# Two small VectorE operations fewer in the routers of an attention kernel with two expert layers

### What does this kernel compute?

```python
h = mab(I, x); x = mab(x, h)              # s = scale*q@kv.T; a = exp(s - max); a /= a.sum + 1e-9
# first expert layer
xn = x / (norm(x) + 1e-6); en = emb / (norm(emb) + 1e-6)
logits = xn @ en.T / tau                  # the argmax is the expert, the softmax's value there the gate
p = exp(logits - logits.max); p /= p.sum + 1e-9
x = p[expert] * (relu(x @ w1[e]) @ w2[e])
# second expert layer
logits = x @ w_gate + modality_bias[modality_id]
p = exp(logits - logits.max); p /= p.sum + 1e-9
out = p[expert] * (relu(x @ w1[e]) @ w2[e])
```

### What was edited?

The denominators of the points' softmax (sum of exponentials + 1e-9) are written to a third row of the gates' tile `gs`, so that the reciprocal of the gate sums (125 x 8 before, 125 x 12 after) covers them; `inverse` with its own reciprocal is gone. That row is written one step ahead of the reciprocal that reads it, and `sums` now waits for the reciprocal that still reads the old content. In `norm` the multiplication by tau is gone; 1/tau is computed once in the setup, and `first_logits` multiplies by it in the same instruction that multiplies by the reciprocal of the norm (a tensor_tensor before, a scalar_tensor_tensor after).

```diff
@@ setup @@
+        taur = sb("taur", [P, 1])
...
-        gs = sb("gs", [TQ, 2, 2, TJ])
+        gs = sb("gs", [TQ, 2, 3, TJ])
...
-        CJ, CF, CG = 11, 2, 5
+        CJ, CF, CG = 10, 2, 5
...
+            done(nc.gpsimd.memset(gs[:, :, :, :], 1.0))
...
@@ -755,6 +757,7 @@
 
             def expert_squares():
                 v.wait_ge(s["consts_loaded"], 16 * 4)
+                nc.vector.reciprocal(taur[:, :], taub[:, :])
                 link(nc.vector.tensor_tensor(enq[:, :], en[:, :], en[:, :], ALU.mult))
                 link(nc.vector.tensor_reduce(ens[:, :], enq[:, :], X, ALU.add))
 
@@ -918,15 +921,11 @@
 
                 def sums():
                     v.wait_ge(s["chunk_exp"], p + 1)
+                    if l1 or l2:
+                        seen("gate_steps")
                     tell(nc.vector.tensor_reduce(st[:, 0, :], ex[:, :, :], X, ALU.add), "router_steps")
                     seen("router_steps")
-                    tell(nc.vector.tensor_scalar(st[:, 1, :], st[:, 0, :], 1e-9, None, ALU.add), "router_steps")
-
-                def inverse():
-                    seen("router_steps")
-                    if l1 or l2:
-                        seen("gate_steps")
-                    nc.vector.reciprocal(st[:, 6, :], st[:, 1, :])
+                    tell(nc.vector.tensor_scalar(gs[:, 0, 2, :], st[:, 0, :], 1e-9, None, ALU.add), "router_steps")
 
                 def second_logits():
                     v.wait_ge(s["logits_done"], J + 1)
@@ -945,21 +944,19 @@
                 def norm():
 
                     v.wait_ge(s["norm_ready"], p + 2)
-                    tell(nc.vector.scalar_tensor_tensor(st[:, 3, :], st[:, 1, :], 1e-6 * S_H, st[:, 2, :], ALU.mult,
+                    seen("router_steps")
+                    tell(nc.vector.scalar_tensor_tensor(st[:, 3, :], gs[:, 0, 2, :], 1e-6 * S_H, st[:, 2, :], ALU.mult,
                                                         ALU.add), "router_steps")
                     seen("router_steps")
-                    tell(nc.vector.tensor_scalar(st[:, 4, :], st[:, 3, :], taub[0:TQ, 0:1], None, ALU.mult),
-                         "router_steps")
-                    seen("router_steps")
-                    tell(nc.vector.reciprocal(st[:, 5, :], st[:, 4, :]), "router_steps")
+                    tell(nc.vector.reciprocal(st[:, 5, :], st[:, 3, :]), "router_steps")
 
                 def first_logits():
                     hold(v, "logits_done", J + 1)
                     seen("router_steps")
-                    tell(nc.vector.tensor_tensor(LG[:, 0, :, :],
-                                                 SM[0:TQ, 128:128 + TJ * NE].rearrange("q (j e) -> q j e", e=NE),
-                                                 st[:, 5, :].unsqueeze(2).to_broadcast([TQ, TJ, NE]), ALU.mult),
-                         "router_steps")
+                    tell(nc.vector.scalar_tensor_tensor(
+                        LG[:, 0, :, :], SM[0:TQ, 128:128 + TJ * NE].rearrange("q (j e) -> q j e", e=NE),
+                        taur[0:TQ, 0:1], st[:, 5, :].unsqueeze(2).to_broadcast([TQ, TJ, NE]), ALU.mult, ALU.mult),
+                        "router_steps")
 
                 def differences():
                     seen("router_steps")
@@ -989,9 +986,9 @@
 
                 def gate_sums():
                     v.wait_ge(s["logit_exp"], c + 3)
-                    tell(nc.vector.tensor_reduce(gs[:, 0, :, :], lex[:, :, :, :], X, ALU.add), "gate_steps")
+                    tell(nc.vector.tensor_reduce(gs[:, 0, 0:2, :], lex[:, :, :, :], X, ALU.add), "gate_steps")
                     seen("gate_steps")
-                    tell(nc.vector.tensor_scalar(gs[:, 0, :, :], gs[:, 0, :, :], 1e-9, None, ALU.add), "gate_steps")
+                    tell(nc.vector.tensor_scalar(gs[:, 0, 0:2, :], gs[:, 0, 0:2, :], 1e-9, None, ALU.add), "gate_steps")
 
                 def gates():
                     seen("gate_steps")
@@ -1007,7 +1004,7 @@
                         skip(1, "gate_steps")
                     if l1:
                         seen("gate_steps")
-                        tell(nc.vector.tensor_tensor(c1[:, now], gs[:, 1, 0, :], st[:, 6, :], ALU.mult), "gate_steps")
+                        tell(nc.vector.tensor_tensor(c1[:, now], gs[:, 1, 0, :], gs[:, 1, 2, :], ALU.mult), "gate_steps")
                     else:
                         skip(1, "gate_steps")
 
@@ -1049,9 +1046,9 @@
                     0: when(ry, ylo),
                     1: when(l1 or l2, gate_sums),
                     2: when(l1 or l2, gates) + when(rx, sums) + when(joint and not rx, lambda: skip(2)),
-                    3: when(l1 or l2, factors) + when(rx, inverse),
+                    3: when(l1 or l2, factors),
                     4: when(ry, second_logits) + when(joint and not ry, lambda: skip(2)),
-                    5: when(rx, norm) + when(joint and not rx, lambda: skip(4)),
+                    5: when(rx, norm) + when(joint and not rx, lambda: skip(3)),
                     6: when(rx, first_logits) + when(joint, differences),
                     7: when(joint, ranks),
                     8: when(xq, score_max),
```

### Where does the old version spend its time?

How to read it: one execution, slowest core, us unless ns; L and a number is a source line. 1 busy time by engine, 2 the same in 40 slices (tenths; PEclk the granted TensorE clock), 3 DMA queues, 4 the chain that set the end, 5 groups by cost and what they waited for, 6 DMA issues and landing times.

```text
span 1102.8 us, 27898 instructions
## 1 busy us (share of the span) xinstructions
PE 987.3 (90%) x6367; PEld 498.8 (45%) x6367; DVE 760.5 (69%) x2224; ACT 666.7 (60%) x1614; POOL 248.8 (23%) x461
## 2 busy tenths in 40 slices
PE   5566473789999999999999999999999999999887
PEld 4445231345444444444444444444454444444433
DVE  3545575657778687777777787777777777877654
ACT  3434163456666666766666666666666666667553
POOL 2759911211111111111111111111111111111100
PEclk9868786789999999999999999999999999999999
DMA  9999372101111101010111111010101111010000
GB/s 194 301 282 297 124 244 67 31 21 28 38 33 28 42 23 47 23 47 24 40 30 37 34 26 44 23 47 23 44 26 38 32 30 41 23 47 23 16 23 21
DMA packets 75163, 70.71 MB, mean 64 GB/s; under 512 B 33370, under 2 KB 61570, under 8 KB 75118
## 3 DMA queue, kind: packets, MB, share of 16 engines
q1 hardware_dynamic: 75118, 70.14, 23.8%
HBM read 40.55 MB, written 23.55 MB: 58 GB/s over the span
## 4 chain that ended last, share of the span: by engine, by line
PE 81%; DMA 8%; POOL 4%; issue 2%; DVE 2%; ACT 1%; SPq 1%; ACTq 0%; DVEq 0%; POOLq 0%
PE y L1273 43%; PE up L1296 22%; PE up L1286 7%; DMA GW<-in_x 3%; DMA wraw<-in_moe_w 2%; PE y L1350 2%; POOL wraw L472 2%; PE TB L1312 1%; DMA x_turned<-GW 1%; POOL W1B L476 1%; PE TB L1336 1%; PE SM L1324 1%; PE up L1212 1%; PE SM L1344 1%; DMA ind<-in_inducing 1%
## 5 line engine op out<-in xcount | busy, mean ns | idle before, releaser
L856 DVE SCALAR_TENSOR_TENSOR hlo<-up,hhi 128x500 f16<-128x500 f32 x736 | 494.0, 672 | 171.5 <-ACT hhi L594 168.7
L594 ACT ACTIVATE hhi<-up 128x500 f16<-128x500 f32 x736 | 424.5, 583 | 170.6 <-PE up L1296 84.6
L1296 PE MATMUL up<-ytb,W1B 128*128 (+1 forms) x1104 | 276.4, 381 | 11.9 <-issue 11.3
L1273 PE MATMUL y<-hhi,W2A 128*128 128x500 f16 x736 | 218.5, 379 | 10.4 <-DVE hlo L856 5.5
L1273 PE MATMUL y<-hhi,GW 128*128 128x500 f16 x736 | 215.4, 374 | 0.4 <-DVE hlo L856 0.4
L1296 PEld LDWEIGHTS up<-ytb,W1B 128*128 x1104 | 108.7, 99 | 149.0 <-issue 40.3
L1286 PE MATMUL up<-E4T,GW 128*128 (+1 forms) x368 | 139.4, 382 | 0.0
L1273 PE MATMUL y<-hlo,W2A 128*128 128x500 f16 x368 | 138.7, 377 | 0.0
L1273 PE MATMUL y<-hlo,GW 128*128 128x500 f16 x368 | 137.5, 374 | 0.0
L1273 PEld LDWEIGHTS y<-hhi,W2A 128*128 x736 | 68.2, 98 | 92.9 <-issue 46.2
L514 POOL TENSOR_TENSOR st<-ss,root 125x4 f32<-125x4 f32 x46 | 46.9, 1019 | 236.4 <-ACT TB L620 236.4
(11 more groups left out here) (165 smaller groups left out, 1066.0 us busy)
## 6 DMA issues: line engine op xcount, KB each, us to landing
wraw<-in_moe_w SPq DMA_DIRECT2D x24, 512.0 KB, 4.7
xth<-x_turned SPq DMA_DIRECT2D x46, 250.0 KB, 2.6
out<-yout SPq DMA_DIRECT2D x46, 250.0 KB
x_turned<-GW SPq DMA_DIRECT2D x10, 1000.0 KB, 13.4
GW<-in_x SPq DMA_DIRECT2D x10, 960.0 KB
W1B<-in_moe_w SPq DMA_DIRECT2D x8, 512.0 KB, 11.9
x_turned<-GW SPq DMA_DIRECT2D x2, 750.0 KB, 9.7
GW<-in_x SPq DMA_DIRECT2D x2, 720.0 KB
```

Source lines behind the costliest of these rows:

```text
L594: nc.scalar.activation(hhi[:, (u % UP) * CT:(u % UP + 1) * CT], ups[u % UP][:, 0:CT], ACT.Relu).then_inc(s["hi_done"], 1)
L856: nc.vector.scalar_tensor_tensor(hlo[:, o:o + CT], ups[u % UP][:, 0:CT], 0.0, hhi[:, o:o + CT], ALU.max, ALU.subtract).then_inc(s["lo_done ...
L1273: ins = mm(y[:, 0:CT], W[:, bass.ds(woff + (fb * 2 * C + o), C)], h[:, k * CT:(k + 1) * CT], start=opens and fb == 0 and n == 0, stop=fb = ...
L1296: ins = mm(ups[k][:, 0:CT], W1B[:, bass.ds(woff + (wl * F + fb * P), P)], ytb[:, bass.ds(yoff + yl * CW, CT)], start=n == 0, stop=n == 2)
```

### How fast was the old version?

| What | Value |
|---|---|
| median of three executions | 1101.46 us |
| the profiled execution, its own time | 1104.6 us |
| its span in the profile | 1102.8 us |
| TensorE busy (matmuls) | 987.3 us, 90% |
| VectorE busy | 760.5 us, 69% |
| ScalarE busy | 666.7 us, 60% |
| share of the chain that ended last: TensorE | 81% |
| the same chain: VectorE | 2% |
| VectorE's hlo (L856) | 736 times, 672 ns each |
| granted TensorE clock of the execution | 0.954 |

### Did it help?

Run time went down by 0.65%.

| | before | after |
|---|---|---|
| median of ten executions | 1101.53 us | 1094.07 us |
| lowest and highest | 1098.09 to 1104.83 us | 1088.02 to 1099.16 us |
| span of the profiled execution | 1102.8 us | 1094.3 us |
| one step of the loop (start to start) | 18.996 us | 18.873 us |
| unit 8's first matmul behind the start ahead of it | 0.49 us | 0.37 us |

The ratio after to before is 0.9935, with a 95% interval of 0.9912 to 0.9958: the kernel is faster, by 4.6 to 9.7 us of 1101.53. A step is the distance of two rows of twelve matmuls that open a step: (1005.79 - 245.96) / 40 us before, (1000.23 - 245.31) / 40 us after.

A forecast was written before the change was run, and what follows sets the result against it. The prediction took TensorE to bound the main loop, with a pause at unit 8 each step; 0.26 us less and 0.07 us more netted 0.19 us, times 43 steps 8.2 us, giving 1093.2 us, range 1089.5 to 1098.5 us.

The forecast's parts named there:

- The pause at unit 8 sets the step: Main loop, each step: TensorE stands still about 0.28 us at unit 8's W2A matmul, waiting for VectorE's late hlo.
- The product with tau takes 0.26 us out of the stretch, the first logits give 0.07 us back for their factor from a tile: VectorE's stretch from TensorE's second router product to unit 8's hlo: net 0.19 us less per step, 8.2 us over 43 steps.
- The idle time swallows the other half: Removed reciprocal and new wait of the sums stand ahead of VectorE's idle 0.86 us, which swallows either sign of their effect.
- The sum: Forecast total: 43 steps x 0.19 = 8.2 us gained, with nothing counted for the removed reciprocal and the sums' new wait.
- The way to the other side: Shared-reciprocal wait and slower first product delay a hlo ahead of unit 8: 0.1 us per step, 1105 us; slower given 0.04.

### Why the prediction landed close, and which step of it failed

**The main cause.** The kernel became faster, 1094.07 us against 1101.53 us (ratio 0.9935, 0.9912 to 0.9958), because the product with tau left a stretch of VectorE's work that ends with hlo of unit 8. (hlo is the 128 x 500 operation of VectorE that TensorE's next products read; a step of the loop has 16 such units, 0 to 15.) TensorE waits for this hlo in every step. With the tau half of the change alone a step fell from 18.996 to 18.792 us and the kernel took 1090.52 us against 1101.71 us. With the shared reciprocal alone a step rose to 19.070 us and the kernel took 1105.85 us. The whole change has both, 18.873 us.

**The pause at unit 8 sets the step: right.** It was forecast that TensorE stood still there for 0.28 us in each step, waiting for hlo, though VectorE has 2% of the chain of waits and is busy for 69% of the time. In all six kernels the step moved with the start of unit 8's matmul: 0.58, 0.49, 0.37, 0.36, 0.28 and 0.28 us behind the matmul ahead for steps of 19.070, 18.996, 18.873, 18.869, 18.792 and 18.779 us.

**The product with tau takes 0.26 us out of the stretch, the first logits give 0.07 us back for their factor from a tile: right.** The way from the norm's sum to the next hlo became 0.27 us shorter and the first logits' 0.06 us longer (242 ns for 181 ns). The net of 0.19 us stood against 0.204 us with the tau half alone.

**The idle time swallows the other half: this step failed.** It was said that the reciprocal that is gone and the new wait of the sums stand ahead of VectorE's idle 0.86 us and so cost nothing. The operations do. What they left behind does not: the logits that end the idle time wait for two things, TensorE's product and the gate steps. (The gate steps are a count of the gates' operations done, on a semaphore.) In the kernel before, this second wait was over at 707.6 us, 1.4 us ahead of the product's arrival, next to the reciprocal that is gone, which waited for the same value. After the change VectorE's sequencer has a register operation of 40 ns at the product's arrival, ahead of the instruction that works out the address of the logits' operand. The logits started 0.69 us behind the product's start in place of 0.60 us. With the wait for the gate steps put ahead of the idle time, and the rest of the change as it is, they started at 0.60 us again and a step took 18.779 us. The wider reciprocal and the later sums were still in that kernel, so they are not the cause. Its steps show this and its time does not: its median was 1094.16 us, no shorter than 1094.07 us, where 3.5 us less were expected, and why is open. With the two waits only swapped nothing was won (0.68 us, 18.869 us), since the wait for the product then became an instruction of its own, 21 ns, ahead of the address instruction of 71 ns. The Trainium skill, "Advanced Engine Details and Errata", section "Sequencer Loop", says that control instructions are executed by the sequencer's own code while instructions for the engine are pushed into a queue. The trace agrees that such instructions take time of their own in the sequencer (40 ns the register operation, 21 ns the wait, 71 ns the address): with one of 21 or 40 ns more between the product and the logits, the logits came 0.08 to 0.09 us later.

**The sum: the other half was put at nothing.** Alone it cost 0.074 us per step. Of the 43 x 0.19 = 8.2 us in the sum only 43 x 0.123 = 5.3 us came from the steps. The time of 1094.07 us was still within 1 us of the forecast of 1093.2 us, and that closeness is in part luck: the medians differ by 7.5 us, 2.2 us more than the steps give. In the two profiled executions 2.8 us came from places behind the loop that the forecast did not have, 1.1 us of shorter idle time and 1.7 us of a clock that did not fall; whether they are in the medians is not shown. The measured difference, 4.6 to 9.7 us, is too wide to tell 5.3 from 8.2 us; the steps tell them apart.

**The way to the other side** was that the new wait for the shared reciprocal and a slower first product make a hlo ahead of unit 8 come late, for 1105 us. It did not happen in the whole change, but for the shared reciprocal the sign was right: the shared reciprocal alone cost 0.074 us per step and gave 1105.85 us, through the later start of the second router's logits and not through the wait of the sums.

The Trainium skill, "VectorE: DVE Perf Modes", section "Rules for kernel authors", advises for chained operations to lower the count of operations and not that of semaphores. In this kernel the first part holds for the tau product and fails for the other half: one operation fewer, and the step 0.074 us longer, for an operation that lay where VectorE idled. Where one wait stood counted too: putting it ahead of the idle time made the step 0.094 us shorter. The measurement decides: what an operation or a wait is worth depended on its side of the idle time.

### What carries over to other kernels?

Look for the one pause of the busy engine that comes back in each step, and follow it to the start of the stretch that ends it; only what leaves that stretch counts, however busy the other engine is. An operation taken from idle time was worth nothing here, and its removal cost: see what waits and register values it had done for the instructions behind it. In front of the instruction that ends an idle time let nothing stand but the wait that must end it; other waits, and the values that they compare with, go ahead of the idle time. In this kernel that made the step 0.094 us shorter; a shorter time of the whole kernel was not shown.

### What did the runs show of the hardware?

- In front of a VectorE instruction with an address worked out at run time, one sequencer instruction more behind the arrival of TensorE's product made it start 0.08 to 0.09 us later, be it a register operation of 40 ns or a wait of 21 ns as an instruction. A second wait that was over ahead of the arrival (707.6 us, the product's row ends at 708.97 us) cost nothing.
- The first logits as an operation with two products, one of them with a factor from a tile, took 61 ns more than with one product (181 to 242 ns for 125 x 32 elements), and of two operations on 125 x 4 elements the one with a factor from a tile took 59 ns more than the one with a constant (229 and 170 ns).
- The reduction of the points' exponentials took 286 ns (median) in place of 234 ns in the kernels where it waits for the reciprocal ahead of it, and 235 ns with the tau half alone, where it does not; its operands had not changed. Its cause was not looked for.
- The clock behind an idle time of TensorE did not go by that time alone. Of the kernel with the tau half alone the two opening rows behind the loop were:

```profile
1011.48 2.70 PE L1295 MATMUL up<-ytb,W1B 128*128 128x500 f16 x12 [3.41 <-issue]
...
1032.95 4.33 PE L1295 MATMUL up<-ytb,W1B 128*128 128x500 f16 x12 [2.79 <-issue]
```

and of the kernel with the shared reciprocal alone the first was

```profile
1027.36 4.39 PE L1294 MATMUL up<-ytb,W1B 128*128 128x500 f16 x12 [3.16 <-issue]
```

Behind 3.41 us of idleness the twelve matmuls took 2.70 us, behind 2.79 and 3.16 us they took 4.33 and 4.39 us. One such fall cost 1.6 to 1.7 us, as much as 14 steps' gain from this change, so that medians of many executions, or the length of a step, have to carry a claim of this size.
